# A scan that hands over to an MLP on one core: where the weight pieces, the diagonals and the two bank pairs stand

## Chip, cores and metric

The kernel runs on one core of a Trainium2 chip. The metric is device time in microseconds of one execution, median over runs. The engines are TensorE (PE), VectorE (DVE), ScalarE (ACT), GpSimd (POOL) and SyncE (SP), each with its own instruction stream; they meet at semaphores. A transfer that SP or ACT issues counts its semaphore up when it has landed.

## The reference, cut to what matters

```
# 1. scan: 4 batches x 8 heads, S = 768 steps, D = 40
for t in range(S):
    y[t]  = r[t] @ state
    Sa    = state @ a[t]
    state = state * w[t] - outer(Sa, b[t]) + outer(v[t], k[t])
# 2. MLP on x = y as 3072 x 320
xn  = x / sqrt(mean(x*x) + 1e-6) * rms_g
x   = (silu(xn @ w_gate) * (xn @ w_val)) @ w_out          # d_ff 1536
# 3. eight experts on all tokens, gates P by 8 rounds of row and column sums
out = sum over e of P[:, e] * (relu(x @ w1[e]) @ w2[e])   # d_ff 1024
```

## The kernel before

**The scan** is done in 12 chunks of 64 steps (NC = 12, i from -3 to 11), with the order of each engine written out by hand in one loop over i. In the last pass (i = NC - 1 = 11) PE runs make_u, the sum of squares of block 0 of the MLP (sum_squares), make_ut, make_ruv parts 0 and 1, then spread, make_y parts 0 and 1, and add_gr. make_ruv part 0 writes the pair of PSUM banks p_u and part 1 the pair p_t; DVE masks each into ruv (mask_ruv, L1095); make_y reads ruv, and writes into p_u once mask_ruv part 0 has read it; add_gr adds to p_u; DVE's scale_y (L1148) reads p_u into p_ex and counts y_scaled; SP's put_y (L506) stores p_ex to DRAM.

**The front of the MLP's block 0** is woven into the same pass. DVE makes the mean of squares, POOL the power -0.5 (rms, L763), DVE four 128x128 diagonals of it (diagonals, L1175), PE multiplies ones by them (spread, line 1505 as all matmuls of the scan), DVE scales the block's rows by that (normalise, L1180), ACT writes the high part x_hi (L916), DVE the low part x_lo (front_lo, L1191). DVE's order before is: mask_ruv 0, mask_ruv 1, diagonals, normalise, front_lo, scale_y.

**The branch.** Each of PE, DVE, ACT and SP then loads a flag that the check of w has set, and jumps over a fallback scan that these inputs don't need (L1782, L1260, L947, L597). POOL has no branch; it waits for again_msq, which DVE counts behind its own branch.

**The MLP** works on 6 blocks of 512 tokens. Each block has 12 steps "up": step i is 16 matmuls of 128x512 (L1818), 8 for the gate half into one bank and 8 for the value half into the next. ACT makes silu (L983), DVE prod = silu * value (L1352), ACT the high part h_hi (L986), POOL the low part h_lo (L783), and PE runs "down" of the step, 12 matmuls of 128x320 (L1830), into acc_bank (pairs 0 and 1). PE's order is up(0), up(1), down(0), up(2), down(1), up(3) and so on. The steps take turns between two pairs of banks, h_bank, pairs 2 and 3 (named p_u and p_t in the scan). Ahead of up(0) of block 0 PE waits for y_scaled = NC, since up(0) writes p_u.

**The weights** come in 18 pieces through two stage buffers. SP loads piece n when piece n-2 has been split; POOL splits it into high and low part: a CAST (L695) and a subtraction (L699). Pieces 0 to 11 are split in the scan. Pieces 12 and 13 are split by POOL between the wait for pe_y and h_lo of step 0, pieces 14 to 17 behind h_lo of steps 0 to 3. up(6) of block 0 waits for piece 14, down(6), down(8) and down(10) for 15, 16 and 17. SP issues the loads of 12, 13 and 14 behind the last put_y and its branch, then reads y for block 1 (read_y), then loads 15 to 17.

Of the kernel before, what the change touches and what calls it, by code (L numbers as in the profile page):

```python
# [22 lines left out]
def build_program(nc, r, k, v, w, a, b, r_T, k_T, v_T, w_T, a_T, b_T, v_S, moe_w_gate, moe_w_val,  # L23
# [34 lines left out]
    NC = S // C  # L58
# [190 lines left out]
    with ctx:  # L249
# [2 lines left out]

        pairs = [ctx.enter_context(nc.psum_tensor(f"pair{i}", [P, 1024], F32)) for i in range(4)]
        acc_bank = [pairs[i // 2][:, 512 * (i % 2):512 * (i % 2) + 512] for i in range(4)]
        h_bank = [pairs[2 + i // 2][:, 512 * (i % 2):512 * (i % 2) + 512] for i in range(4)]
        p_lm, p_w, p_u, p_t = pairs

        pe_lm, pe_bk, pe_w, pe_u, pe_ut, pe_ds, pe_st, pe_ruv, pe_y, pe_m, pe_t32, pe_z32, pe_m2, pe_z12 = (
# [137 lines left out]
        def valid(n):  # L396
            return 0 <= n < NC
# [274 lines left out]
        def _(pool):  # L672
# [36 lines left out]
            def split_first(n):  # L709
                kind, c = PIECES1[n]  # L710
                if kind == UP:
                    src = stage[:, n % 2, 0:FH]
                    parts = up_parts(*up_pieces[c], slice(0, FH))
                else:
                    src = stage[:, n % 2, 0:2 * DM].rearrange("p (c n) -> p c n", n=DM)
                    parts = wo_dn[:, 2 * c:2 * c + 2, 0, :], wo_dn[:, 2 * c:2 * c + 2, 1, :]
                split_piece(n % 2, n // 2 + 1, 2 * n, src, *parts)
# [59 lines left out]
            def mlp_lo(blk, k0, tail, prep):  # L777
                last_blk = isinstance(blk, int) and blk == NB - 1
                for kind, i in schedule(tail, prep):
                    if kind == "up":  # L780
                        u = FC1 * blk + i
                        pool.wait_ge(hi_done, u + 1)
                        pool.tensor_tensor(h_lo[:, i % 2, :], prod[:, i % 2, :], h_hi[:, i % 2, :].bitcast(F32),  # L783
                                           ALU.subtract).then_inc(lo_done, 1)
                        if isinstance(blk, int) and blk == 0 and IN_SCAN + 2 + i < NPIECE1:
                            split_first(IN_SCAN + 2 + i)
                        if last_blk and i >= FC1 // 2:
                            pool.wait_ge(bank_full, 2 * W_FIRST)
                            if i == FC1 // 2:
                                split_expert_piece(0, 0, 0)  # L790
                            split_expert_piece(0, 0, i - FC1 // 2 + 1)
                    elif kind == "sum":
                        rms(blk + 1)
# [9 lines left out]
            pool.tensor_tensor(rinv[:, :], msq[:, :], minus_half[:, :], ALU.pow).then_inc(again_rinv, 1)  # L803
            pool.wait_ge(pe_y, NC)
            pool.sem_inc(pool_begun, 1)
            for n in range(IN_SCAN, IN_SCAN + 2):
                split_first(n)
            blocks(pool, mlp_lo)

            def split_expert(par, e):  # L810
# [221 lines left out]
        def _(dve):  # L1032
# [72 lines left out]
            def mask_ruv(n, part):  # L1105
                dve.wait_ge(pe_ruv, 2 * n + part + 1)
                wait_pos(dve, pe_y, n)
                masked(ruv[:, part, :, :, :], (p_u, p_t)[part]).then_inc(ruv_masked, 1)
# [55 lines left out]
            def mean_square(q, bank, blk):  # L1164
                dve.wait_ge(bank_full, 2 * q + 2)
                wait_pos(dve, rinv_ready, blk)
                if not (isinstance(blk, int) and blk == 0):
                    dve.wait_ge(again_rinv, 1)
                mean(bank, msq_ready)
                dve.wait_ge(msq_ready, blk + 1)  # L1170
                dve.sem_inc(pair_free, 1)
# [37 lines left out]
            for i in range(-3, NC):  # L1209
                if i == -2:  # L1210
                    dve.wait_ge(pool_set, NSET_POOL)
                if valid(i + 2):
                    mask_lm(i + 2, 0)
                    mask_lm(i + 2, 1)
                if i >= 0 and valid(i + 1):
                    next_g(i + 1)
                if i == NC - 1:
                    fold(0)
                    dve.wait_ge(bad_counted, 1)
                    dve.tensor_scalar(w_flag[0:1, 0:1], acc_bank[1][0:1, 0:1], 0.5, None, ALU.is_gt).then_inc(flag_ready, 1)  # L1220
                    mean_square(0, acc_bank[0], 0)
                if valid(i):
                    mask_ruv(i, 0)
                    mask_ruv(i, 1)
                if i == NC - 1:
                    dve.wait_ge(g_in, 64)
                    dve.wait_ge(rinv_ready, 1)
                    diagonals(diag0, diag_ready)
                    normalise(1, acc_bank[1], 0)
                    dve.wait_ge(yc_stored[0], 64 * (NC // 2))  # L1230
                    dve.sem_inc(chunk_seen, 1)
                    front_lo(0)
                if valid(i + 3):
                    decay_after(i + 3)
                    decay_whole(i + 3)
                    decay_before(i + 3)
                if valid(i + 1):
                    mask_m(i + 1)
                    close_t32(i + 1)
                    close_z32(i + 1)  # L1240
                if valid(i + 3):
                    scale_a(i + 3)
                    scale_x(i + 3)
                if valid(i):
                    scale_y(i)
                if 2 * (i + 3) + 1 < NCHK:
                    check(2 * (i + 3))
                    check(2 * (i + 3) + 1)
                if i == 5:
                    dve.wait_ge(chk_count, 2 * NCHK)  # L1250
                    dve.tensor_reduce(w_bad[:, :], w_ext[:, :, :], AX.X, ALU.max).then_inc(chk_all, 1)
                    dve.wait_ge(chk_all, 1)
                    dve.tensor_scalar(w_all[:, 0:1], w_bad[:, 0:1], W2_MAX, None, ALU.is_gt).then_inc(flag_step, 1)
                    dve.tensor_scalar(w_all[:, 1:2], w_bad[:, 1:2], -W2_MIN * W2_MIN, None, ALU.is_gt)\
                       .then_inc(flag_step, 1)
                    dve.wait_ge(flag_step, 2)
                    dve.tensor_tensor(w_any[:, :], w_all[:, 0:1], w_all[:, 1:2], ALU.add).then_inc(flag_step, 1)
# [237 lines left out]
        def _(pe):  # L1495
# [3 lines left out]
            def go():  # L1499

                pe.sem_inc(pe_begun, 1)
# [234 lines left out]
            for i in range(-2, NC):  # L1736
                if valid(i + 2):
                    make_lm(i + 2, 0)
                if valid(i):
                    make_u(i)  # L1740
                if valid(i + 2):
                    make_lm(i + 2, 1)
                if i == NC - 1:
                    count_bad()
                    sum_squares(0, acc_bank[0], 0)
                    pe.wait_ge(u_copied, NC)
                    go()
                elif valid(i):
                    make_ds(i)
                if valid(i):  # L1750
                    make_ut(i, 0)
                    make_ut(i, 1)
                if valid(i + 2):
                    turn_bk(i + 2, 0)
                if valid(i):
                    make_ruv(i, 0)
                if valid(i + 2):
                    turn_bk(i + 2, 1)
                if valid(i):
                    make_ruv(i, 1)  # L1760
                if i >= 0 and valid(i + 1):
                    turn_g(i + 1)
                if i == NC - 1:
                    spread(1, acc_bank[1], 0, diag0)
                if valid(i):
                    make_y(i, 0)
                    make_y(i, 1)
                if valid(i + 1):
                    make_m(i + 1)
                if valid(i):  # L1770
                    add_gr(i)
                if valid(i + 1):
                    add_mv(i + 1)
                    make_t32(i + 1)
                    make_z32(i + 1)
                    make_m2(i + 1)
                    add_g(i + 1)
                    make_z12(i + 1)
# [62 lines left out]
            def mlp_up(q, par, blk, i):  # L1841
                pe.wait_ge(pair_free, q - 1)
                if i == 0:
                    pe.wait_ge(xn_lo, blk + 1)
                if isinstance(blk, int) and blk == 0 and i % (FC1 // 2) == 0:
                    pe.wait_ge(split_step, 2 * (PIECES1.index((UP, 11 if i else 5)) + 1))
                up(h_bank[2 * par], wg_up[2 * i // FC1], i % (FC1 // 2), blk).then_inc(bank_full, 1)
                up(h_bank[2 * par + 1], wv_up[2 * i // FC1], i % (FC1 // 2), blk).then_inc(bank_full, 1)
# [49 lines left out]
                pe.wait_ge(split_step, 2 * (NPIECE1 + n))  # L1898

            pe.wait_ge(pair_free, 2)  # L1900
            go()
            pe.wait_ge(y_scaled, NC)
            go()
            mlp_up(2, 0, 0, 0)
            blocks(pe, mlp)
# [89 lines left out]
```

## Time and profile before

| | |
|---|---|
| runs | 2334.14, 2334.48, 2341.46 us; median 2334.48 |
| the profiled execution's own time | 2341.1 us |
| its span, first to last instruction | 2339.4 us |
| mean granted clock of PE | 0.978 of full |
| busy: PE, PEld | 2192.0 us (94%), 1987.3 us (85%) |
| busy: DVE, POOL, ACT | 748.6, 492.0, 446.7 us |
| scan, until the first matmul of the MLP | 526.0 us |

PE is the engine matmuls run on, PEld its loading of weights, which overlaps. The last row of the table is the place in the span at which this change works: until there the scan is a chain over all engines, behind it PE is nearly always busy. A fp32 matmul of the scan shows as two records.

### The profile page before, as it was taken

What the parts mean: (1) busy time and instruction counts of PE and PEld (TensorE: products, weight loads), DVE (VectorE), ACT (ScalarE), POOL (GpSimd) and SP (SyncE); (2) the same over time, 40 slices, a digit from 0 to 9 for tenths busy, and PEclk for the clock granted to TensorE, in tenths of its full rate; (3) what the DMA queues carried; (4) which work ended last, traced back from release to release, by engine and by line L of the source; (5) the groups of instructions that cost most, each with busy time, mean ns of one, the idle gap of its engine ahead of it and who ended that gap; (6) DMA issues with size and microseconds to landing.
All of it is one profiled execution on the core that took longest, in us unless ns stands there. A gap on an engine that the chain in (4) does not pass through costs nothing.

```text
span 2339.4 us, 52543 instructions
## 1 busy us (share of the span) xinstructions
PE 2192.0 (94%) x22030; PEld 1987.3 (85%) x22030; DVE 748.6 (32%) x1172; ACT 446.7 (19%) x705; POOL 492.0 (21%) x695
## 2 busy tenths in 40 slices
PE   2788888878999999999999999999999999999999
PEld 1777787867888888899999999999999999999998
DVE  7364644331222222532222222222222222222222
ACT  0121212122222222211111111111111111111111
POOL 5343533234222223230300300300300300300000
PEclk9999988988999999999999999999999999999999
DMA  3555544322000000010100100100100100100000
GB/s 81 100 106 99 103 91 99 71 57 57 14 14 13 22 0 22 29 50 0 50 0 0 50 0 0 50 0 0 49 0 0 49 0 0 40 0 0 11 22 34
DMA packets 216079, 81.09 MB, mean 35 GB/s; under 512 B 180736, under 2 KB 200192, under 8 KB 215936
## 3 DMA queue, kind: packets, MB, share of 16 engines
q1 hardware_dynamic: 160016, 71.10, 12.9%
q10 hardware_dynamic: 55920, 7.87, 2.2%
q8 instruction: 117, 1.92, 0.3%
q14 instruction: 26, 0.21, 0.0%
HBM read 66.34 MB, written 12.58 MB: 34 GB/s over the span
## 4 chain that ended last, share of the span: by engine, by line
PE 78%; SPq 7%; POOL 7%; DMA 3%; issue 3%; DVE 1%; ACT 0%; ACTq 0%; DVEq 0%; POOLq 0%
PE pair L1818 41%; PE pair L1830 34%; POOL tt L736 3%; POOL tt_tmp L731 3%; PE pair L1505 2%; SPq L446 2%; SPq L475 1%; SPq L484 1%; SPq L506 1%; DMA l_in<-l_scratch 1%; DMA l_scratch<-lm 1%; DMA z_scratch<-zz 1%; SPq L435 0%; SPq L464 0%; POOL zz L739 0%
## 5 line engine op out<-in xcount | busy, mean ns | idle before, releaser
L1830 PE MATMUL pair<-e_dn,h_hi 128*128 128x320 f32 x3072 | 680.1, 308 | 0.0
L1818 PE MATMUL pair<-x_hi,e_up 128*128 (+1 forms) x1920 | 625.4, 391 | 0.0
L1373 DVE SCALAR_TENSOR_TENSOR h_lo<-pair,h_hi 128x512 fp32r<-128x512 f32 x384 | 265.5, 691 | 958.7 <-ACT h_hi L999 958.4
L1830 PEld LDWEIGHTS pair<-e_dn,h_hi 128*128 128x128 f32 x3072 | 529.1, 188 | 30.0 <-issue 0.5
L1830 PE MATMUL pair<-e_dn,h_lo 128*128 128x320 f32 x1536 | 474.6, 309 | 0.0
L1818 PE MATMUL pair<-x_lo,e_up 128*128 (+1 forms) x1152 | 453.6, 394 | 0.0
L999 ACT ACTIVATE h_hi<-pair 128x512 fp32r<-128x512 f32 x384 | 230.0, 599 | 1146.3 <-PE pair L1818 1146.3
L1818 PEld LDWEIGHTS pair<-x_hi,e_up 128*128 128x128 f32 x1920 | 360.6, 188 | 66.0
L1830 PEld LDWEIGHTS pair<-e_dn,h_lo 128*128 128x128 f32 x1536 | 288.3, 188 | 0.0
L1818 PEld LDWEIGHTS pair<-x_lo,e_up 128*128 128x128 f32 x1152 | 216.2, 188 | 33.4
L695 POOL CAST e_up<-stage 128x512 fp32r<-128x512 f32 x48 | 29.4, 613 | 839.1 <-PE pair L1830 812.7
L783 POOL TENSOR_TENSOR h_lo<-prod,h_hi 128x512 fp32r<-128x512 f32 x72 | 98.3, 1365 | 276.5 <-ACT h_hi L986 276.2
L1352 DVE TENSOR_TENSOR prod<-silu,pair 128x512 f32<-128x512 f32 x72 | 49.5, 688 | 271.1 <-PE pair L1818 271.1
L1830 PE MATMUL pair<-wo_dn,h_hi 128*128 128x320 f32 x576 | 128.8, 311 | 7.1 <-POOL h_lo L783 7.1
L1818 PE MATMUL pair<-x_hi,wg_up 128*128 (+1 forms) x360 | 120.2, 399 | 3.0 <-DVE p_ex L1148 3.0
L1818 PE MATMUL pair<-x_hi,wv_up 128*128 (+1 forms) x360 | 117.6, 392 | 0.0
L1830 PEld LDWEIGHTS pair<-wo_dn,h_hi 128*128 128x128 f32 x576 | 100.2, 190 | 13.0 <-POOL h_lo L783 7.5
L1386 DVE SCALAR_TENSOR_TENSOR acc<-pair,gates,acc 128x320 f32 (+1 forms) x168 | 80.9, 545 | 36.8 <-PE pair L1830 36.8
L1505 PE MATMUL pair<-a_t,x_bk 40*64 40x64 f32 x1536 | 38.3, 262 | 56.0 <-DVE x_bk L1090 47.0
L1830 PE MATMUL pair<-wo_dn,h_lo 128*128 128x320 f32 x288 | 89.7, 311 | 0.0
L1818 PE MATMUL pair<-x_lo,wg_up 128*128 (+1 forms) x216 | 85.7, 397 | 0.0
L1818 PE MATMUL pair<-x_lo,wv_up 128*128 (+1 forms) x216 | 84.5, 391 | 0.0
(165 smaller groups left out, 2043.8 us busy)
## 6 DMA issues: line engine op xcount, KB each, us to landing
stage<-in_moe_w_dram SPq DMA_DIRECT2D x96, 128.0 KB, 2.7
stage<-in_moe_w_dram SPq DMA_DIRECT2D x64, 160.0 KB, 2.9
w_ext<-in_w_T_dram SPq DMA_DIRECT2D x48, 80.0 KB
x_raw<-in_b_T_dram SPq DMA_DIRECT2D x24, 160.0 KB
x_raw<-in_k_T_dram SPq DMA_DIRECT2D x24, 160.0 KB
a_raw<-in_a_T_dram SPq DMA_DIRECT2D x24, 160.0 KB
w_chk<-in_w_dram SPq DMA_DIRECT2D x16, 240.0 KB, 6.5
uv_s<-in_v_dram ACTq DMA_DIRECT2D x24, 160.0 KB, 4.4
```

The lines of the kernel that those rows point to most:

```text
L446: sp.dma_start(l_dram[n % 2, blk, half].rearrange("h s t -> s h t"), lm[n % 2][at:at + BLK, half, :, BLK * blk:BLK * (blk + 1)])\
L695: pool.tensor_copy(hi, src).then_inc(split_step, 1)
L731: pool.tensor_tensor(tt_tmp[:, 0:rest, 0:cols], l_now[:, s, s + 1:BLK].unsqueeze(2).broadcast_to([P, rest, cols]), tt[:, s, 0:cols].unsque ...
L736: pool.tensor_tensor(tt[:, s + 1:BLK, 0:cols], tt[:, s + 1:BLK, 0:cols], tt_tmp[:, 0:rest, 0:cols], ALU.subtract).then_inc(solve_step, 1)
L783: pool.tensor_tensor(h_lo[:, i % 2, :], prod[:, i % 2, :], h_hi[:, i % 2, :].bitcast(F32), ALU.subtract).then_inc(lo_done, 1)
L999: act.activation(h_hi[:, fc % 2, :], h_bank[fc % 4][:, :], ACT.Relu).then_inc(relu_done, 1)
L1352: dve.tensor_tensor(prod[:, i % 2, :], silu[:, i % 2, :], h_bank[2 * par + 1][:, :], ALU.mult).then_inc(pair_free, 1)
L1373: dve.scalar_tensor_tensor(out=h_lo[:, fc % 2, :], in0=h_bank[fc % 4][:, :], scalar=0.0, in1=h_hi[:, fc % 2, :].bitcast(F32), op0=ALU.max, ...
L1386: dve.scalar_tensor_tensor(out=dst, in0=acc_bank[j][:, 0:DM], scalar=gate, in1=dst, op0=ALU.mult, op1=ALU.add).then_inc(acc_added, 1)
L1505: return pe.matmul(dst, lhs, rhs, start=start, stop=stop, skip_group_check=True)
L1818: last = pe.matmul(bank[:, :], weights[:, wt, cols], x[:, xt, at], start=(i == 0), stop=(i == len(parts) - 1))
L1830: last = pe.matmul(acc_bank[j][:, 0:DM], h[:, fc % 2, cols], weights[:, part, fc, :], start=(fc == 0 and i == 0), stop=(fc == chunks - 1 a ...
```

## The change

Three things are moved. On POOL pieces 12 and 13 are no longer split ahead of the MLP's blocks: piece 12 + i is split behind h_lo of step i, for i = 0 to 5. In the last pass of the scan DVE makes the diagonals right behind the mean of squares, ahead of mask_ruv part 0, and normalise stands between the two mask_ruv; PE's spread stands between make_ruv part 0 and part 1. The two pairs of h_bank change places, so that step 0 of the MLP writes p_t and step 1 p_u; the wait for y_scaled moves from ahead of up(0) to ahead of up(1).

```diff
-        h_bank = [pairs[2 + i // 2][:, 512 * (i % 2):512 * (i % 2) + 512] for i in range(4)]
+        h_bank = [pairs[3 - i // 2][:, 512 * (i % 2):512 * (i % 2) + 512] for i in range(4)]
...
-                        if isinstance(blk, int) and blk == 0 and IN_SCAN + 2 + i < NPIECE1:
-                            split_first(IN_SCAN + 2 + i)
+                        if isinstance(blk, int) and blk == 0 and IN_SCAN + i < NPIECE1:
+                            split_first(IN_SCAN + i)
...
             pool.sem_inc(pool_begun, 1)
-            for n in range(IN_SCAN, IN_SCAN + 2):
-                split_first(n)
             blocks(pool, mlp_lo)
...
                     mean_square(0, acc_bank[0], 0)
+                    dve.wait_ge(rinv_ready, 1)
+                    diagonals(diag0, diag_ready)
                 if valid(i):
                     mask_ruv(i, 0)
+                if i == NC - 1:
+                    dve.wait_ge(g_in, 64)
+                    normalise(1, acc_bank[1], 0)
+                if valid(i):
                     mask_ruv(i, 1)
                 if i == NC - 1:
-                    dve.wait_ge(g_in, 64)
-                    dve.wait_ge(rinv_ready, 1)
-                    diagonals(diag0, diag_ready)
-                    normalise(1, acc_bank[1], 0)
                     dve.wait_ge(yc_stored[0], 64 * (NC // 2))
...
+                if i == NC - 1:
+                    spread(1, acc_bank[1], 0, diag0)
                 if valid(i):
                     make_ruv(i, 1)
                 if i >= 0 and valid(i + 1):
                     turn_g(i + 1)
-                if i == NC - 1:
-                    spread(1, acc_bank[1], 0, diag0)
...
+                if isinstance(blk, int) and blk == 0 and i == 1:
+                    pe.wait_ge(y_scaled, NC)
...
             pe.wait_ge(pair_free, 2)
-            go()
-            pe.wait_ge(y_scaled, NC)
             go()
             mlp_up(2, 0, 0, 0)
```

## Rows read from the trace of the kernel before

**Rows 1.** Waits of PE, 500 to 550 us: who waited for whom, us, times, longest.

```profile
PE pair L1830 <- POOL h_lo L783: 7.1, 1, 7.1
PE pair L1505 <- issue: 3.5, 2, 2.2
```

**Rows 2.** The chain that ended last, in order of time: start, us, what.

```profile
545.80 4.76 PE pair L1818 x16
550.56 1.75 PE pair L1830 x12
552.31 3.65 PE pair L1818 x16
```

**Rows 3.** Windows: stretch, us, busy of PE, PEld, DVE, ACT, POOL, granted clock, DMA share, GB/s.

```profile
537.80:542.20 4.40, 0.00 (x0) 0.00 (x0) 0.00 (x0) 0.00 (x0) 4.05 (x5) 0.50 0.58 176
...
561.40:2335.00 1773.60, 1772.18 (x9776) 1593.55 (x9775) 482.58 (x852) 341.08 (x560) 265.93 (x242) 1.00 0.06 17
```

**Rows 4.** PE's instructions in order of time: start, us, what [idle before <-releaser].

```profile
509.12 1.75 PE L1505 MATMUL pair<-r_t,uv_t 40*64 40x64 f32 x104 [1.33 <-DMA r_t<-in_r_T_dram]
513.02 0.58 PE L1505 MATMUL pair<-r_t,uv_t 40*64 40x64 f32 x24 [2.15 <-issue]
517.02 2.07 PE L1505 MATMUL pair<-diag,ones 128*128 128x128 f32 x8 [3.42 <-DVE diag L1175]
519.02 2.75 PE L1505 MATMUL pair<-ruv,bk_s 128*40 128x64 f32 x64
521.89 1.10 PE L1505 MATMUL pair<-r_t,g_n 40*40 40x64 f32 x64
526.02 0.47 PE L1818 MATMUL pair<-x_hi,wg_up 128*128 128x512 f32 x1 [3.02 <-DVE p_ex L1148]
```

**Rows 5.** DVE's instructions in order of time.

```profile
510.35 1.23 DVE L1095 TENSOR_TENSOR ruv<-pair,mask 128x1024 f32<-128x1024 f32 x1 [4.79 <-PE pair L1505]
513.65 1.23 DVE L1095 TENSOR_TENSOR ruv<-pair,mask 128x1024 f32<-128x1024 f32 x1 [2.08 <-PE pair L1505]
514.79 2.17 DVE L1175 TENSOR_SCALAR diag<-ident,rinv 128x128 f32<-128x128 f32 x4
519.13 2.07 DVE L1180 SCALAR_TENSOR_TENSOR xn_w<-y_in,g_col,pair 128x512 f32<-128x512 f32 x3 [2.17 <-PE pair L1505]
522.83 1.76 DVE L1191 TENSOR_TENSOR x_lo<-xn_w,x_hi 128x1536 fp32r<-128x1536 f32 x1 [1.64 <-ACT x_hi L916]
524.51 1.22 DVE L1148 TENSOR_TENSOR p_ex<-pair,p_ex 104x1024 f32<-104x1024 f32 x1
```

**Rows 6.** POOL's instructions in order of time.

```profile
505.88 1.06 POOL L763 TENSOR_TENSOR rinv<-msq,minus_half 128x4 f32<-128x4 f32 x1
...
507.81 1.81 POOL L699 TENSOR_TENSOR wg_up<-stage,wg_up 64x768 fp32r<-64x768 f32 x1
...
535.24 0.82 POOL L695 CAST wv_up<-stage 128x768 fp32r<-128x768 f32 x1 [9.77 <-DMA stage<-in_moe_w_val_dram]
...
540.91 1.26 POOL L783 TENSOR_TENSOR h_lo<-prod,h_hi 128x512 fp32r<-128x512 f32 x1
```

**Rows 7.** ACT's instructions in order of time.

```profile
521.32 1.49 ACT L916 ACTIVATE x_hi<-xn_w 128x1536 fp32r<-128x1536 f32 x1 [12.43 <-DVE xn_w L1180]
...
532.28 0.63 ACT L986 ACTIVATE h_hi<-prod 128x512 fp32r<-128x512 f32 x1 [3.13 <-DVE prod L1352]
```

**Rows 8.** The transfers that SP issues, in order of time (us is the issuing).

```profile
525.82 2.07 SPq L506 DMA_DIRECT2D y_T<-p_ex  x4
531.19 7.95 SPq L523 DMA_DIRECT2D stage<-in_moe_w_val_dram  x6
```

**Rows 9.** The diagonals' line, all blocks: duration in ns min/median/max, first and last start.

```profile
L1175 DVE TENSOR_SCALAR diag<-ident,rinv x24: 274/282/1549, 514.8 to 851.9; 128x128 f32<-128x128 f32 x24
```

**Rows 10.** The branches of SP and of PE: ns min/median/max, start.

```profile
L597 SPq COMPARE_BRANCH  x1: 55/55/55, 528.5 to 528.5; - x1
...
L1782 PEldq COMPARE_BRANCH  x1: 236/236/236, 523.3 to 523.3; - x1
```

## The prediction, made before the changed kernel was run

> **What bounds the kernel now.** I read the waits of PE by stretch first. Behind 560 us PE waits for nothing: the window to 2335 us shows 1772.18 us of matmuls in 1773.60 at granted clock 1.00 [rows 3]. So whatever is gained or lost ahead of that stretch moves the end by the same amount, and nothing that other engines wait for behind it counts. Ahead of it the waits view has 7.1 us of PE for h_lo [rows 1] and two issue waits. Then I read each engine's instructions in order of time from 500 to 545 us, to see what stood ahead of each wait.
>
> Two holes lie at the hand-over. The first: make_ruv ends at 513.6, and until up(0) at 526.02 PE does only spread, make_y and add_gr, 5.9 us of work at rows that total 12.4 us [rows 4]. The chain is mask_ruv 1 (to 514.88), diagonals (to 516.96), spread (to 519.09), normalise (to 521.20), x_hi (to 522.81), x_lo (to 524.59), scale_y (to 525.73), up(0) [rows 4, 5, 7]. The second: up(1) ends at 535.1 and down(0) starts 7.1 later [rows 1], since POOL splits pieces 12 and 13 (535.24 to 540.9) and only then makes h_lo(0), whose input h_hi(0) was ready at 532.91 [rows 6, 7]. POOL itself had waited 9.77 for the load of piece 12, which SP issued at 531.19, behind put_y and its branch [rows 6, 8].
>
> **h_lo(0) ahead of the pieces.** POOL's order becomes h_lo(0), 12, h_lo(1), 13, and so on. By the old clock times h_lo(0) would run from about 533.0 to 534.3, before up(1) ends at 535.1: the 7.1 wait goes. PE's granted clock had fallen to 0.50 in that hole [rows 3]. From the end of up(1), 535.14, to the end of up(2), 545.80 + 4.76 = 550.56, it took 15.4 us; the same down and up cost 1.75 + 3.65 = 5.40 in the next step at full clock [rows 2]. So this part is worth 15.4 - 5.4 = 10.0 us: 7.1 of wait, 2.9 of half clock. If the clock should fall all the same, 7.1.
>
> **Spread, diagonals, normalise.** rinv is ready at 506.94 [rows 6], so the diagonals can start at 507.0, in a stretch in which DVE waits 4.79 for make_ruv part 0 [rows 5]. They took 2.17, but a lone one takes 0.28, and the longest of all 24 took 1.55 [rows 9]; that one ran beside a split on POOL. At the new place a subtraction of POOL runs from 507.81 to 509.62 [rows 6], so I bound them from 1.1 (no blocking) to 3.6 (blocked up to 509.6, then the rest): they end between 508.1 and 510.6. The Trainium skill (SBUF — State Buffer, "Terms") says that DVE and GpSimd share a port pair that one of them holds for the whole instruction, the other blocking; it speaks against this new place, and the long diagonal agrees with it. make_ruv part 0 is 64 of the 104 records that took 1.75, so it ends at 510.2 [rows 4]. Spread takes 1.0 at full clock (2.07 was at half) and ends at 511.2 to 511.6. Price of the blocking on PE: 0 to 0.4.
>
> Part 1 of make_ruv: PE stood 2.15 for its own issue after the 104th record, until 513.02 [rows 4]. I take this for instruction fetch, at a fixed place of the stream: spread's 8 records now stand before it, and 32 records (0.5 us) behind it instead of 24, end 513.7. Without the stall it would be 512.2. DVE: mask_ruv 0 to 511.6 (at the late end 511.8), normalise 2.07, to 513.8; mask_ruv 1 behind it, 1.23, to 515.1. It ended at 514.88 before, so make_ruv part 1 being held, or normalise being ahead, costs 0.2; even without the stall normalise would hold it to there. make_y part 0 runs under it; part 1 goes from 515.1 to 516.5 (half of 2.75), add_gr to 517.6 [rows 4]. Beside it ACT makes x_hi 513.9 to 515.4, DVE x_lo to 517.2. So all that up(0) needs is there at A = 517.6, the end of add_gr, where it was 522.99: 5.4 earlier.
>
> **The bank pairs.** Before, up(0) came 3.02 behind add_gr, for scale_y [rows 4]. Now it doesn't wait for it; what stays is PE's flag load and branch, which ended at 523.3 + 0.24, 0.55 behind add_gr [rows 10]. I take 0.7, up(0) at 518.3. scale_y has no x_lo ahead of it and ends at A + 1.3 = 518.9; up(1), at 522 or later, doesn't wait. Gain at up(0): 526.0 - 518.3 = 7.7.
>
> **What is late next: the load of piece 12.** From scale_y's end (525.73) to POOL's start on piece 12 (535.24) were 9.5 us of put_y, SP's branch and the load [rows 5, 6, 8]; these follow scale_y, so now 528.4. A split is 2.84 (two from 535.24 to 540.91), h_lo 1.26 [rows 6]: h_lo(1) is ready at 518.9 + 9.5 + 2.8 + 1.3 = 532.5. PE gets to down(1) at 518.3 + 9.1 (up(0) and up(1) as before, with a fall of the clock in them) + 5.4 = 532.8; with full clock throughout at 531.0, and then it waits for POOL until 532.5. Either way 532.5 to 532.8, against 550.56: 17.8 earlier. Behind that POOL needs 1.3 + 2.8 = 4.1 in a step of 5.40, so it keeps ahead; piece 14 is split near 540 and up(6) starts near 551, pieces 15 to 17 have 14 us and more. y for block 1 is loaded behind the load of 14, which follows the split of 12: about 7 us earlier too, and ACT needs it only behind h_hi(3).
>
> **The sum.** 7.7 at up(0) and 10.0 at down(0) are 17.7, by the other way 17.8. I take off 1.2 for the port (0 to 0.4), for one more fetch in add_gr that faster PE work may uncover (0 to 1.5) and for a slower landing of piece 12: 16.5. Against the profiled execution's own 2341.1 (span 2339.4) that gives 2324.6. The median is 6.6 lower than that execution, so 2334.5 - 16.5 = 2318.0; the three runs span 7.3, and I can't tell from the trace whether the runs near the median lose as much in these holes.
>
> **Rivals.** *Only POOL's order pays* (0.10). Up(0) is held where it was because the new DVE order, the port and a branch of PE that turns out dear use up the 7.7: gain 8 to 10, 2325. For it: SP's branch was followed by 2.5 us of nothing before its first load (528.6 to 531.19) [rows 8, 10]. If PE paid that, up(0) would be at A + 3.1 = 520.7, gain 15.3, 2319.2. Against more than that: PE's branch jumps over a shorter body. I count this case of 15.3 to the main one, with 0.15 of its share. The Trainium skill (Runtime: NRT & Kernel Launch, "Instruction fetch mechanics") says that a taken branch to outside the pages at hand stalls for a fetch, which speaks for PE's branch being dear; SP's row agrees, PE's was hidden under scale_y.
>
> *The pieces' loads come onto the path* (slower, 0.03). Pieces 12 to 17 now each stand between two h_lo, and POOL doesn't go on while one has not landed. It decides from the point where a load lands later than the h_lo before it: up to about 3.9 of uncovered load (531.19 to 535.12, by POOL's start less 0.1) for six pieces is 23.4. Set against the 16.5, this is 2334.5 + 6.9 = 2341.4. Against it: loads are issued two pieces ahead, so that each has up to 10.8 us.
>
> *Back in balance* (0.06). The same mechanism for four pieces, 15.6: 2333.6, no change. Or: the runs near the median had no half clock and a shorter wait than the profiled one.
>
> *Main* (0.81): both holes closed, 2318.
>
> **How the numbers follow.** The main case has 0.81, its own range 2315 to 2321.5. For 8 in 10 with the two unsettled things (where between 2334 and 2341, less the gain, the median falls, and the case of POOL alone) the range is 2314 to 2326. A measurement of this kernel tells about 0.3%, 7 us, from no change; main, and POOL alone, are faster than that: 0.91; balance 0.05 to 0.06; slower 0.03 to 0.04.
>
> **What would show it.** In the profile after: the wait of down(0) for h_lo gone, h_lo(0) ahead of the first CAST of wv_up; up(0) at about 518.3, released by add_gr or PE's own issue rather than L1148; diagonals at 507, spread behind the 64th record of make_ruv; a wait of down(1) for h_lo of 0 to 2 us; clock 1.00 from down(0) on; PE without waits behind 540. It would be wrong if mask_ruv 1 ended later than 516, if the diagonals ended later than 511, if PE stood more than 3 us behind its branch, or if POOL waited for a stage load in each step.

## The result, and the profile after

| | before | after |
|---|---|---|
| median, 20 runs each | 2335.80 us | 2323.61 us |
| range | 2330.29 to 2343.73 | 2316.91 to 2334.60 |
| ratio, 95% interval | | 0.9944 (0.9933 to 0.9956) |
| the profiled execution | 2341.1 | 2324.17 |
| its span | 2339.4 | 2322.5 |
| up(0) starts / down(0) / down(1) | 526.02 / 542.23 / 550.40 | 518.96 / 526.29 / 533.40 |

The changed kernel is faster by 0.56% (0.44 to 0.67), 13 us. The two profiled executions differ by 16.9 in span, the medians by 12.2. The forecast was 2318.0 with a gain of 16.5. The profiles overstate the difference of the medians because the profiled execution of before was 5.3 us over its median, and that of the changed kernel 0.6 over its own.

In what follows the stages of the scan have the names of the section on the kernel before, and "part 1" is make_ruv part 1. The waits of PE from 500 to 550 us after the change (us in total, times, longest); they answer to [rows 1]:

```profile
PE pair L1505 <- issue: 2.1, 2, 1.3
PE pair L1830 <- POOL h_lo L783: 1.5, 1, 1.5
PE pair L1505 <- DVE ruv L1093: 1.0, 1, 1.0
PE pair L1505 <- DMA r_t<-in_r_T_dram: 1.0, 1, 1.0
PE pair L1818 <- DVE x_lo L1189: 0.8, 1, 0.8
```

The 7.1 for h_lo is 1.5, and it stands now ahead of down(1); the waits for scale_y and for the diagonals are gone. PE's instructions in order of time, to set beside [rows 4]:

```profile
509.30 1.16 PE L1505 MATMUL pair<-r_t,uv_t 40*64 40x64 f32 x64 [1.02 <-DMA r_t<-in_r_T_dram]
510.52 1.16 PE L1505 MATMUL pair<-diag,ones 128*128 128x128 f32 x8
511.60 0.69 PE L1505 MATMUL pair<-r_t,uv_t 40*64 40x64 f32 x32
513.06 0.69 PE L1505 MATMUL pair<-r_t,uv_t 40*64 40x64 f32 x32 [0.77 <-issue]
513.69 1.09 PE L1505 MATMUL pair<-ruv,bk_s 128*40 128x64 f32 x32
515.82 1.09 PE L1505 MATMUL pair<-ruv,bk_s 128*40 128x64 f32 x32 [1.04 <-DVE ruv L1093]
517.02 1.10 PE L1505 MATMUL pair<-r_t,g_n 40*40 40x64 f32 x64
518.96 0.47 PE L1818 MATMUL pair<-x_hi,wg_up 128*128 128x512 f32 x1 [0.83 <-DVE x_lo L1189]
...
533.40 0.56 PE L1830 MATMUL pair<-wo_dn,h_hi 128*128 128x320 f32 x2 [1.54 <-POOL h_lo L783]
```

Read it from the top. Spread stands behind the 64th record of make_ruv. The issue stall now comes behind the 32nd record of part 1, again the 104th from make_ruv's start (64 + 8 + 32), and ends at 513.06, as it ended at 513.02 before [rows 4]: the moved work fills the time in which PE waited for its own stream. DVE, which answers to [rows 5]:

```profile
507.48 2.98 DVE L1173 TENSOR_SCALAR diag<-ident,rinv 128x128 f32<-128x128 f32 x4 [1.25 <-POOL rinv L763]
...
511.80 2.06 DVE L1178 SCALAR_TENSOR_TENSOR xn_w<-y_in,g_col,pair 128x512 f32<-128x512 f32 x3
514.45 1.22 DVE L1093 TENSOR_TENSOR ruv<-pair,mask 128x1024 f32<-128x1024 f32 x1 [0.59 <-DVE xn_w L1178]
515.59 2.93 DVE L1189 TENSOR_TENSOR x_lo<-xn_w,x_hi 128x1536 fp32r<-128x1536 f32 x1
518.45 1.21 DVE L1146 TENSOR_TENSOR p_ex<-pair,p_ex 104x1024 f32<-104x1024 f32 x1
```

and POOL, beside [rows 6]:

```profile
511.33 1.55 POOL L699 TENSOR_TENSOR wo_dn<-stage,wo_dn 128x640 fp32r<-128x640 f32 x1
514.57 0.72 POOL L695 CAST wo_dn<-stage 128x640 fp32r<-128x640 f32 x1 [1.69 <-DMA stage<-in_moe_w_out_dram]
515.37 1.54 POOL L699 TENSOR_TENSOR wo_dn<-stage,wo_dn 128x640 fp32r<-128x640 f32 x1
...
524.30 1.29 POOL L783 TENSOR_TENSOR h_lo<-prod,h_hi 128x512 fp32r<-128x512 f32 x1 [4.10 <-ACT h_hi L984]
529.25 0.83 POOL L695 CAST wv_up<-stage 128x768 fp32r<-128x768 f32 x1 [3.66 <-DMA stage<-in_moe_w_val_dram]
530.16 1.84 POOL L699 TENSOR_TENSOR wv_up<-stage,wv_up 128x768 fp32r<-128x768 f32 x1
532.08 1.27 POOL L783 TENSOR_TENSOR h_lo<-prod,h_hi 128x512 fp32r<-128x512 f32 x1
```

h_lo(0) is done at 525.6, ahead of the end of up(1) at 526.3. h_lo(1) stands behind the load and split of piece 12, and down(1) waits 1.54 for it. x_lo took 2.93 where it took 1.76 before [rows 5], beside a subtraction of POOL that ended at 516.9. normalise ends at 513.86, but mask_ruv 1 starts only at 514.45: between the two stands DVE's own wait for the results of normalise (xn_ready in the kernel), the 0.59 of the row. Behind down(1) PE has no wait left: the window of 1770 us from 550 has 1766.66 of matmuls at granted clock 1.00.

```profile
550.00:2320.00 1770.00, 1766.66 (x9748) 1588.65 (x9746) 481.37 (x850) 339.92 (x558) 266.88 (x243) 1.00 0.06 17
```

### The profile page after: what moved, and what is told of

The parts are those of the page before. It is cut to its first block, busy times and chain, and to the rows that moved or that the text cites. A ratio compares the mean times of both kernels' runs of the same rounds, so it can differ in the third digit from the quotient of the medians.

```text
span 2322.5 us, 52544 instructions
## 1 busy us (share of the span) xinstructions
PE 2183.5 (94%) x22030; PEld 1980.1 (85%) x22030; DVE 749.8 (32%) x1172; ACT 446.9 (19%) x705; POOL 491.8 (21%) x695
## 4 chain that ended last, share of the span: by engine, by line
PE 78%; SPq 7%; POOL 7%; DMA 4%; issue 3%; DVE 1%; DVEq 0%; POOLq 0%; ACTq 0%; ACT 0%
PE pair L1818 41%; PE pair L1830 34%; POOL tt L736 3%; POOL tt_tmp L731 3%; SPq L446 2%; PE pair L1505 2%; SPq L475 2%; DMA l_in<-l_scratch 1%; SPq L484 1%; SPq L506 1%; DMA l_scratch<-lm 1%; DMA z_scratch<-zz 1%; SPq L435 0%; SPq L464 0%; POOL zz L739 0%
```

## The experiments

A measure without the noise of the scan: the stretch from the first matmul of make_ruv in the last pass to the first of down(1), read from the PE rows of each profile. From down(2) to the end of the span every profile has 1783.5 or 1783.6 us, so the stretch holds the effect at this place to 0.1 us. Where a profile's scan is late, both ends shift. A gain in us in this section is a stretch or, for runs, the ratio times the time of before.

| kernel | up(0) start | down(0) start | stretch | runs: ratio (95%) |
|---|---|---|---|---|
| before, two profiles | 526.02, 527.86 | 542.23, 544.28 | 41.3, 41.1 | 1 |
| e1, POOL's order | 525.57 | 534.53 | 31.6 | 0.9940 (0.9920 to 0.9960) |
| e2, the scan's order | 523.04 | 539.53 | 34.4 | 0.9972 (0.9955 to 0.9988) |
| e3, the banks | 526.72 | 544.32 | 41.2 | 1.0004 (0.9986 to 1.0022) |
| e5, before, early loads | 528.23 | 537.18 | 31.2 | 0.9946 (0.9926 to 0.9965) |
| e9, POOL and scan | 524.62 | 532.00 | 25.7 | 0.9931 (0.9912 to 0.9950) |
| e10, POOL and banks | 527.75 | 536.71 | 29.6 | 0.9973 (0.9957 to 0.9989) |
| changed, three profiles (e4, e12) | 518.96, 523.36, 525.25 | 526.29, 530.70, 532.59 | 24.1, 23.9, 26.3 | 0.9944, 0.9925, 0.9932 |
| e6, changed, early loads | 518.62 | 525.98 | 22.6 | 0.9920 (0.9899 to 0.9942) |
| e7, changed, piece 11 later | 527.54 | 534.88 | 24.9 | 0.9925 (0.9902 to 0.9948) |
| e11, changed, both | 522.97 | 531.90 | 24.8 | 0.9922 (0.9902 to 0.9942) |

### The three parts alone (e1, e2, e3) and the changed kernel again (e4)

e1 has only this of the diff, e2 only the edits of the scan's order, e3 only those of h_bank and y_scaled:

```diff
-                        if isinstance(blk, int) and blk == 0 and IN_SCAN + 2 + i < NPIECE1:
-                            split_first(IN_SCAN + 2 + i)
+                        if isinstance(blk, int) and blk == 0 and IN_SCAN + i < NPIECE1:
+                            split_first(IN_SCAN + i)
...
-            for n in range(IN_SCAN, IN_SCAN + 2):
-                split_first(n)
```

> The kernel before with POOL's order alone changed (h_lo(0) ahead of pieces 12 and 13). My account, by the clock times of the profile before: up(0) stays at 526, down(0) starts at 535.1 without a wait, h_lo(1) is ready at 539.4, down(1) starts at 540.5 instead of 550.6: 10.0 us earlier, of which 7.1 is wait and 2.9 is half clock, so 7 to 10 us in the median. Rival, that POOL's order pays only once the scan is earlier: 0 us.

> The kernel before with the scan's order alone changed (diagonals, spread and normalise earlier). My account: add_gr ends 5.4 us earlier and scale_y 6 us earlier, up(0) at 520; h_lo(0) follows the load of piece 12 and two splits, 9.5 + 5.7 + 1.3 behind scale_y, so down(0) comes 6.0 us earlier and so does the end: -6 us. Rival, that the loss ahead of up(0) and the one ahead of down(0) are separate and add up: -7 to -8, with the wait of down(0) still 7.1.

> The kernel before with the pairs of banks exchanged alone (up(0) does not wait for y_scaled). My account: up(0) starts 1 to 1.3 us earlier, bound by x_lo at 524.6, and all of it goes into a longer wait of down(0) for h_lo(0), 8.3 us instead of 7.1, since the load of piece 12 follows scale_y: 0 us in time. Rival, that each of the three edits pays by itself: -1.2 us.

> The changed kernel once more, for a second profile beside the first and on the same chip as the parts. The first profile shows no half clock at the hand-over, where that of before lost 1.8 us in up(0) and up(1) and 2.9 us in down(0) and up(2). If that is the rule in every execution, this one shows 1.00 from spread to down(1) again and the time is 17 us under before; if the falls of the clock come and go from one execution to the next, this profile has one somewhere between 510 and 535 us or the time is only 12 to 13 us under before, which is what the waits alone give (7.7 less 0.6 at up(0), 7.1 less 1.5 at down).

The stretches are 9.6, 6.8 and 0 us shorter than before, where 10.0, 6.0 and 0 were expected. e1's waits (columns as above) have no line for h_lo at all; in e2 that wait stays and most of the gain is ahead of it; in e3 up(0) waits only 0.9 for x_lo, and the wait for h_lo takes that back (10.1 and not 8.3, since up(0) and up(1) also ran 1.6 us faster, with less of the half clock, and that is lost in it too). In e2 down(0) comes 6.0 earlier behind make_ruv than before, as expected; the other 0.8 of its gain is down(0) and up(2) with less of the half clock, 7.3 us for 8.2, so the rival of 7 to 8 falls, if narrowly:

```profile
PE pair L1503 <- issue: 3.5, 2, 2.2
PE pair L1503 <- DVE diag L1173: 3.4, 1, 3.4
PE pair L1816 <- DVE p_ex L1146: 3.0, 1, 3.0
```

```profile
PE pair L1832 <- POOL h_lo L783: 7.4, 1, 7.4
PE pair L1820 <- DVE p_ex L1148: 1.9, 1, 1.9
```

```profile
PE pair L1830 <- POOL h_lo L783: 10.1, 1, 10.1
...
PE pair L1818 <- DVE x_lo L1191: 0.9, 1, 0.9
```

(e1, e2, e3 in this order.) So neither "POOL's order pays only once the scan is earlier" nor "each of the three pays by itself" holds. The first two do pay by themselves, and add up: 9.6 and 6.8 are 16.4 of the 17.2 that all three give in the first profile. e1's runs gave 14 us (9 to 19) where its stretch has 9.6; the interval covers it. The second profile of the changed kernel, e4, repeats the first: a stretch of 23.9, clock 1.00 from 505 on. Its runs gave 0.9925 (0.9897 to 0.9953), 17.5 us.

### The late load of piece 12 (e5, e6), one more split moved (e7), before again (e8)

e5 makes this edit in the kernel before, e6 in the changed one:

```diff
             for n in range(EARLY + 2, IN_SCAN):
                 load_piece(n)
+            for n in range(IN_SCAN, IN_SCAN + 2):
+                load_piece(n)
             put_y(NC - 1)
...
-            for n in range(IN_SCAN, IN_SCAN + 3):
+            for n in range(IN_SCAN + 2, IN_SCAN + 3):
                 load_piece(n)
```

e7, in the changed one:

```diff
-            for n in range(EARLY + 2, IN_SCAN):
+            for n in range(EARLY + 2, IN_SCAN - 1):
                 split_first(n)
...
-                        if isinstance(blk, int) and blk == 0 and IN_SCAN + i < NPIECE1:
-                            split_first(IN_SCAN + i)
+                        if isinstance(blk, int) and blk == 0 and IN_SCAN - 1 + i < NPIECE1:
+                            split_first(IN_SCAN - 1 + i)
```

> The kernel before, with one thing else: SP issues the loads of pieces 12 and 13 ahead of the last put_y and its branch. POOL's order stays: both splits ahead of h_lo(0). If the wait of down(0) was the late load, as my account has it, both pieces are split by about 531, h_lo(0) follows h_hi(0) at 533 to 534.3 and the wait is gone with POOL's order unchanged: 10 us from make_ruv to down(1), like the run of POOL's order alone. If it was the order (two splits of 2.8 us each in front of h_lo(0)), 7.1 us of wait shrink by no more than about 2, since the splits still take 5.7.

> The changed kernel, with the loads of pieces 12 and 13 issued ahead of the last put_y. What was left of the wait, 1.2 to 1.5 us of down(1) for h_lo(1) behind the split of piece 12, goes: down(1) 1.2 to 1.5 us earlier than in the changed kernel, no wait of PE from up(0) on. The rival, that put_y delayed by two more loads or the traffic of the loads beside x_lo costs as much again: 0 us. Against the kernel before: 18.8 us from make_ruv to down(1).

> The changed kernel with one piece more behind h_lo: piece 11 + i is split behind h_lo(i), so that no split of POOL runs from 515 to 517 us. If x_lo took 2.7 to 2.9 us instead of 1.76 because POOL's subtraction ran beside it, it takes 1.76 here and up(0) starts 0.3 to 0.8 us earlier, then bound by PE's branch. Piece 11 has landed long before, so h_lo(1) stands behind that split and not behind the load of 12: the 1.2 to 1.5 us of wait of down(1) go as well. Together 1.5 to 2.3 us under the changed kernel. Rival, that x_lo is long for another reason (its input from ACT, late): it stays at 2.7 to 2.9.

> The kernel before once more, for a second profile. Both profiles of the changed kernel took 24 us from make_ruv to down(1), where before took 41.3, a gain of 17.3 for which the medians give 13 to 17.5. If the stretch of the kernel before varies with where the clock falls, this one is 38 to 42 us long with the same waits; if it is 41.3 again, the difference lies in the scan ahead of it or in chance.

e5 is the run that says what the 7.1 us were. POOL's order is the old one, and the wait is gone with it. POOL's rows:

```profile
527.62 0.82 POOL L697 CAST wv_up<-stage 128x768 fp32r<-128x768 f32 x1
...
531.46 1.83 POOL L701 TENSOR_TENSOR wv_up<-stage,wv_up 128x768 fp32r<-128x768 f32 x1
535.26 1.30 POOL L785 TENSOR_TENSOR h_lo<-prod,h_hi 128x512 fp32r<-128x512 f32 x1 [1.97 <-ACT h_hi L988]
```

Both pieces are split by 533.3, and h_lo(0) waits for ACT. The bound was the load that SP issues behind put_y and its branch; the order on POOL only put h_lo(0) behind it. Either cure shortens the stretch by 10 us.

e6 takes away the last wait for h_lo (stretch 22.6, 1.3 to 1.5 under the two undelayed profiles of the changed kernel). It also shows the contention of x_lo from the other side; DVE's row, then POOL's:

```profile
515.25 1.75 DVE L1191 TENSOR_TENSOR x_lo<-xn_w,x_hi 128x1536 fp32r<-128x1536 f32 x1
```

```profile
515.47 2.11 POOL L697 CAST wo_dn<-stage 128x640 fp32r<-128x640 f32 x1 [2.96 <-DMA stage<-in_moe_w_out_dram]
```

Here x_lo came first and took 1.75, and POOL's CAST, 0.72 elsewhere, took 2.11 and ended at 517.6. In the changed kernel POOL came first and x_lo took 2.93. In e7, with nothing of POOL beside it, x_lo took 1.75, and down(1) waits for no h_lo: up(0) to down(1) took 12.8 there for 14.4 in the changed kernel. The row of x_lo in e7:

```profile
523.27 1.75 DVE L1189 TENSOR_TENSOR x_lo<-xn_w,x_hi 128x1536 fp32r<-128x1536 f32 x1
```

Its whole stretch is 24.9 all the same, not the 22 that was expected, since from make_ruv to up(0) it took 12.2 for 9.7, with spread, part 1 and make_y at the lower clock. Of x_lo and POOL's instruction, the one that started second paid. The Trainium skill (SBUF — State Buffer, "Terms") says of DVE and GpSimd that the loser of their shared port pair blocks fully; the three durations agree. up(0) is none the earlier for the short x_lo: it stands 0.8 to 0.9 behind the end of add_gr in e6 and e7 as in the changed kernel, now with PE's issue named: the flag load (0.49) and the branch (0.24) stand there. So the long x_lo of the changed kernel cost nothing at up(0).

e8: the stretch of before is 41.1, the waits 7.3 and 3.2 again, so the stretch of before is the same in its two profiles, which by the expectation leaves the scan ahead of it, or chance. Both are of executions above the median, though (2341.1 and 2342.8 us, with medians of before from 2335.8 to 2339.7); how long the stretch is in an execution near the median no profile shows.

### Pairs of the parts (e9, e10), both further edits (e11), the changed kernel again (e12)

e9 is the changed kernel without the edits of h_bank and y_scaled, e10 the one without those of the scan. e11 is e7 with piece 12 loaded ahead of put_y:

```diff
             for n in range(EARLY + 2, IN_SCAN):
                 load_piece(n)
+            load_piece(IN_SCAN)
             put_y(NC - 1)
```

> The changed kernel without the exchange of bank pairs: POOL's order and the scan's order, up(0) waiting for y_scaled again. My account by the stretch from make_ruv to down(1), in which before takes 41.2 us and the changed kernel 24.0: up(0) comes about 1.2 us later than in the changed kernel, but down(1) waits for h_lo(1), which follows scale_y and the load of piece 12, so the wait only shrinks to 0 to 0.5 us and the stretch stays at 24.0 to 24.3. Rival, that each edit has its own share: 25.2 us.

> The changed kernel without the scan's reordering: POOL's order and the exchange of banks. Stretch from make_ruv to down(1): POOL's order alone has 31.6 us, with down(1) just unheld; up(0) comes 1.1 us earlier and down(1) is then bound by the load of piece 12 at about the same place: 30.4 to 31.4 us. Rival, that the exchange pays nothing here either: 31.6.

> The changed kernel with piece 11 behind h_lo(0) and the load of piece 12 issued ahead of the last put_y: no split of POOL beside x_lo and no load on the way of h_lo(1). Expected stretch from make_ruv to down(1) 22.3 to 22.8 us, that is 1.3 us under the changed kernel and 18.7 under before; no wait of down(1). Not less, since PE's own branch holds up(0) at 0.8 to 0.9 us behind add_gr. Rival, that moving one more split into the steps makes h_lo late later on: a wait of a down for h_lo at step 2 to 6.

> The changed kernel a third time, for more runs of it on the chip of the parts. The stretch from make_ruv to down(1) should be 24.0 us again, 17.2 under before; the first comparison gave 13 us by its means, the second 16.5. If the stretch is the whole effect, this one gives 17 us within its interval; if the rest of the scan gives something back, nearer 13.

e12 is the one of the three profiles with a fall of the clock. Its stretch is 26.3 where 24.0 was expected, 2.3 longer than those of the other two profiles of the same kernel. Windows of the first profile of the changed kernel, then of e12 (stretch, us, busy of PE, PEld, DVE, ACT, POOL, granted clock, DMA share, GB/s):

```profile
505.00:515.00 10.00, 7.62 (x192) 6.71 (x192) 7.08 (x11) 4.00 (x5) 7.67 (x7) 1.00 0.49 115
515.00:525.00 10.00, 8.24 (x123) 7.00 (x124) 5.35 (x4) 3.30 (x5) 3.55 (x4) 1.00 0.16 37
```

```profile
505.00:515.00 10.00, 6.87 (x156) 6.31 (x157) 3.23 (x9) 5.04 (x6) 8.75 (x6) 0.95 0.50 107
515.00:525.00 10.00, 9.13 (x200) 8.24 (x199) 6.67 (x7) 2.77 (x2) 4.52 (x4) 0.54 0.14 38
```

The granted clock is 0.54 in 515 to 525, so nearly always at the lower of its two levels (1.2 and 2.4 GHz), and the same instructions take longer: spread, make_y and add_gr.

```profile
514.62 2.07 PE L1505 MATMUL pair<-diag,ones 128*128 128x128 f32 x8
...
520.84 1.94 PE L1505 MATMUL pair<-ruv,bk_s 128*40 128x64 f32 x32 [0.37 <-DVE ruv L1093]
522.88 1.73 PE L1505 MATMUL pair<-r_t,g_n 40*40 40x64 f32 x64
```

Against 1.16, 1.09 and 1.10 in the first profile. So the changed kernel has stretches of 24 and of 26, its scan still has small holes, and whether the clock falls there differs from one execution to the next. Three profiles don't tell how often.

e9 has a stretch of 25.7, over the 24.0 to 24.3 that was expected and over the 25.2 of the rival. A fall of the clock stands in it too (0.75 in 515 to 525), so the stretch can't decide between them; it lies between those of the changed kernel. Its runs gave 0.9931, and those of e12 beside it 0.9932. In the waits, up(0) comes 1.58 behind add_gr, for scale_y, instead of 0.84, and down(1) waits 0.94 for h_lo instead of 1.15 to 1.54. So of the 0.7 that the exchange gives at up(0), 0.2 to 0.6 come back as a longer wait at down(1). That it pays little or nothing in the whole is shown alone by e3, and here only not contradicted.

e10 is not settled. Its profile has 29.6, a little better than the 30.4 to 31.4 expected, while its runs gave 0.9973, a gain of 6 us where e1, without the banks, had 14. The two ratios differ by 0.0033, with 0.0026 either way, so chance alone is unlikely, though among a dozen comparisons not excluded. The MLP's start is not where it is lost: from up(0) to down(0) both profiles took 8.96. In e10's profile make_ruv starts at 512.98, in e1's at 508.30, and the spans are 2331.6 and 2328.9: in these two profiles the loss stands ahead of the stretch, where neither has an edit, and the granted clock of the first 505 us was 0.91 and 0.93. Whether that is more than the luck of two executions stays open.

e11 has no wait for h_lo, but a stretch of 24.8 where 22.3 to 22.8 was expected: up(0) and up(1) took 8.9 together instead of 7.3, at a partly lower clock (0.90 in 515 to 525, 0.93 in 525 to 535), and add_gr has a stall of PE's issue of 0.35 in it, of the kind for which the prediction had a term. Its ratio of 0.9922 is not to be told from those of e6 and of the changed kernel; e6 and e11 lie lowest, at 18 us under before, and the 1.4 us that they should have over the changed kernel are less than the runs can tell.

## Why the prediction was right, and where it was off

**h_lo(0) ahead of the pieces.** Right: 9.6 alone for the 10.0 forecast, and down(0) follows up(1) with no wait. e5 adds that the two splits alone would not have held h_lo(0): with the loads early the old order has no wait either.

**Spread, diagonals, normalise.** Right in place, with two costs missed. The diagonals took 2.98 within the bounds of 1.1 to 3.6, and ended at 510.46, as make_ruv part 0 did, so the blocking cost PE nothing; part 1 behind the stall came at the same time as before. The first miss is "mask_ruv 1 behind it, 1.23, to 515.1": it puts nothing between normalise and mask_ruv 1, and DVE's wait for its own result took 0.59 there, the same in all eight profiles with this order. mask_ruv 1 ended at 515.67, add_gr at 518.12 instead of 517.6. The stall of PE's issue was not what held them: e6 has none in make_ruv, and its mask_ruv 1 starts 5.3 us behind make_ruv, where the changed kernel has 5.2. The second miss is "DVE x_lo to 517.2": I weighed the contention with POOL for the diagonals and not for x_lo, which met the split of piece 11 and ended at 518.52. At up(0) it cost nothing, as e6, e7 and e11, with an x_lo of 1.75, have up(0) 0.84 to 0.90 behind add_gr too. It held scale_y, which started 0.33 behind add_gr and in e6 0.07, and with it the load of piece 12.

**The bank pairs.** up(0) came at 518.96 for 518.3: 0.5 for the later add_gr, and 0.84 behind it instead of 0.7, so the rival of a dear branch of PE (3.1) fell. But counting 7.7 at up(0) and 10.0 at down(0) as one sum credits the exchange with what doesn't reach the end: alone it is worth 0.

**What is late next.** Right in mechanism. down(1) came at 533.40, where 532.5 to 532.8 was forecast, and its wait, put at 0 to 2 us, was 1.54. From the end of scale_y to POOL's start on piece 12 it took 9.6, as before (519.66 to 529.25); scale_y itself ended 0.8 later than forecast, for the two costs above, and that is nearly all of the miss. down(1) of before stands at 550.40 in its row, not at the 550.56 of the prediction, so it moved by 17.0.

**The size.** The profile's gain, 16.9 in span, is the 17.7 less 0.8. That the 1.2 taken off comes near this is luck: of its three terms the port cost PE nothing, no fetch showed in add_gr, and the landing took 0.1 more, while the waits that did cost, of DVE for its own result and of scale_y for x_lo, are not among them.

The median came out 5.6 over the forecast of 2318.0, within the range of 2314 to 2326 but outside the main case's own, 2315 to 2321.5. Of this, 1.3 is the base, since all 20 runs of before have a median of 2335.8 and the first three had 2334.5, and 4.3 is the gain, 12.2 for 16.5. All runs of both kernels together (32 of the changed one, 73 of before) have means of 2323.9 and 2338.5, a difference of 14.7, with about 1.9 either way. Two terms can be seen, and neither is proven. The half clock: the prediction let the changed kernel lose none of it in the end (1.8 and 2.9 us were seen in the profile of before), and it lost 2.3 in e12, so that the mean of its three stretches is 24.8, or 16.5 under before. The scan ahead of the stretch: make_ruv starts at 509.3, 513.6 and 513.3 in the three profiles of the changed kernel and at 509.1 and 511.0 in the two of before, 2.0 us later in the mean, and the spans differ by 14.4 in the mean, close to what the runs give. No edit stands there, the granted clock up to 505 us was 0.93, 0.91 and 0.91 against 0.92 and 0.91, and five profiles that spread by 4 us can't tell this from chance.

**The rivals.** Loads onto the path (slower) and balance both failed: POOL's wait for a load stood once in the MLP, at piece 12 (3.66 us), and it cost PE 1.5. "Only POOL's order pays" had 2325, which the median of 2323.6 can't exclude; that up(0) starts 7.1 earlier, and that e2 alone is worth 6.8, does. From the next step on the splits fit into the step of 5.40 beside h_lo.

## What to carry to other kernels

When an engine waits for a small product, follow the engine that makes it back to its own wait: here the 7 us of PE were a load that SP issued behind an unrelated store and a branch, and either an earlier load or another order cured it. A gain ahead of such a wait counts only if it also makes earlier what the wait is for: the scan's order moved scale_y, and with it the load, and was kept whole (e2); the exchange of banks moved only up(0), and came to nothing (e3). So compute when each of the two paths is ready, and take the later. To measure an effect of 0.5% in a kernel whose own runs vary by that much, take a stretch between two instructions in the profile, and take several profiles, since a fall of the clock can move it by 2 us.

## What the runs showed of the hardware

- x_lo of DVE and a split of POOL, both with all operands in SBUF, took turns, the later one paying: x_lo 1.75 alone and 2.93 behind POOL; POOL's CAST 0.72 alone and 2.11 behind x_lo. Not every meeting costs: in the changed kernel normalise (2.06) and mask_ruv 1 (1.22), which read one operand from PSUM, ran beside POOL's subtraction (1.55) and CAST (0.72), and all four took what they take alone.
- SP stood 2.6 us behind its branch in both kernels (1.7 in e5, 3.1 in e3), while PE's first matmul came 0.83 to 0.90 us behind the last one ahead of its branch in the changed kernel, e6, e7 and e11 (0.65 in e12), flag load of 0.49 and branch of 0.24 included. The Trainium skill (Runtime: NRT & Kernel Launch, "Instruction fetch mechanics") has a stall for targets outside the pages at hand; SP's gap agrees with it, PE's leaves no room for more than 0.3 us.
- The same kernel had granted clock 1.00 in one execution and 0.54 in another from 515 to 525 us, and spread took 1.16 in the one and 2.07 in the other.
